# Token blocks of 384 instead of 512 in a fused attention and two-MLP kernel

## The edit

The block is 384 tokens, so there are 12 blocks instead of 9, and an attention unit covers 6 chunks instead of 8. Every buffer, matmul and elementwise operation that was 512 columns wide is 384 wide; the PSUM views are cut to the first 384 columns of a bank. The weights and the fold are as before, and so is the order of the work in a block.

```diff
-TB = 512
+TB = 384
 NB = TOKENS // TB
 LAST = NB - 1
 PAIRS = HEADS // 2
...
-        stats = sb("stats", [P, 2, 3, 8], F32)
+        stats = sb("stats", [P, 2, 3, CB], F32)
...
-        hid = PS[:, 0:4, :]
-        acc = PS[:, 4:8, :]
+        hid = PS[:, 0:4, :TB]
+        acc = PS[:, 4:8, :TB]
         ps_f = PS[:, 4:6, :]
 
-        banks = [[PS[:, 2, :], PS[:, 3, :]], [PS[:, 0, :], PS[:, 1, :]]]
+        banks = [[PS[:, 2, :TB], PS[:, 3, :TB]], [PS[:, 0, :TB], PS[:, 1, :TB]]]
```

## The program it belongs to

```python
# attention: batch 8, heads 8, seq 576, head_dim 64, chunk 64
scores = scale * np.matmul(q_c, k_c.transpose(0, 1, 2, 4, 3))
scores = scores - np.max(scores, axis=-1, keepdims=True)
attn = np.exp(scores)
attn = attn / (np.sum(attn, axis=-1, keepdims=True) + 1e-09)
out = np.matmul(attn, v_c)
# first MLP: w_in 512 x 2048, w_out 2048 x 512
h = x @ w_in
g = h * np.cos(h)
x = g @ w_out
# second MLP: w1, w2 512 x 1024, w3 1024 x 1024, w_out2 1024 x 512
a = x @ w1
b = x @ w2
out = (a * b @ w3) @ w_out2
```

## Baseline

| | us |
|---|---|
| median of the timed runs (1547.71 to 1548.16) | 1547.93 |
| profiled execution, its span | 1541.3 |
| TensorE busy (8112 matmuls) | 1529.2 (99%) |
| weight loads busy | 1250.2 (81%) |
| VectorE busy | 755.1 (49%) |
| ScalarE busy | 645.2 (42%) |
| HBM traffic, mean over the span | 52 GB/s |

### One profiled run, no edit

One profiled execution on the slowest core, in us unless ns is written; L12 is line 12 of the kernel. 1 busy time (PEld: TensorE's weight loads), 2 busy tenths in 40 slices (PEclk: granted clock), 3 DMA queues, 4 the chain that ended last, 5 costly groups with the idle time before them and its releaser, 6 DMA issues.

```text
span 1541.3 us, 21268 instructions
## 1 busy us (share of the span) xinstructions
PE 1529.2 (99%) x8112; PEld 1250.2 (81%) x8112; DVE 755.1 (49%) x1236; ACT 645.2 (42%) x1018; POOL 0.7 (0%) x7
## 2 busy tenths in 40 slices
PE   7999999999999999999999999999999999999999
PEld 5878888888888888888888888888888888888887
DVE  6577666666666666666666675222121212212121
ACT  5665655546555455555555544122121212212121
POOL 0000000000000000000000000000000000000000
PEclk9999999999999999999999999999999999999999
DMA  9622211211102121120110212010110101001000
GB/s 293 203 81 66 83 35 28 61 40 49 41 22 67 27 61 27 34 65 23 33 57 26 69 55 96 1 55 0 54 54 0 54 0 54 32 23 54 0 27 27
DMA packets 38127, 80.12 MB, mean 52 GB/s; under 512 B 3792, under 2 KB 3792, under 8 KB 38096
## 3 DMA queue, kind: packets, MB, share of 16 engines
q1 hardware_dynamic: 36944, 77.61, 16.1%
q10 hardware_dynamic: 1152, 2.10, 0.4%
HBM read 58.72 MB, written 20.97 MB: 52 GB/s over the span
## 4 chain that ended last, share of the span: by engine, by line
PE 96%; DMA 2%; ACT 1%; DVE 1%; issue 0%; SPq 0%; ACTq 0%; DVEq 0%
PE banks L312 31%; PE banks L314 30%; PE banks L313 30%; PE banks L371 2%; PE banks L345 2%; DMA fold_spill<-fold_st 2%; PE banks L355 1%; ACT weights L514 0%; DMA raw<-w_out 0%; DVE weights L729 0%; ACT x_raw L543 0%; ACT fold_st L550 0%; DVE r_buf L813 0%; DVE hidden_parts L729 0%; DVE r_buf L811 0%
## 5 line engine op out<-in xcount | busy, mean ns | idle before, releaser
L312 PE MATMUL banks<-x_parts,weights 128*128 128x512 f32 x1152 | 457.9, 398 | 0.0
L314 PE MATMUL banks<-x_parts,weights 128*128 128x512 f32 x1152 | 448.9, 390 | 0.0
L313 PE MATMUL banks<-x_parts,weights 128*128 128x512 f32 x1152 | 448.9, 390 | 0.0
L312 PE MATMUL banks<-hidden_parts,weights 128*128 128x512 f32 x864 | 337.2, 390 | 0.1
L314 PE MATMUL banks<-hidden_parts,weights 128*128 128x512 f32 x864 | 336.3, 389 | 0.0
L313 PE MATMUL banks<-hidden_parts,weights 128*128 128x512 f32 x864 | 336.3, 389 | 0.0
L312 PEld LDWEIGHTS banks<-x_parts,weights 128*128 128x128 f32 x1152 | 216.3, 188 | 49.8 <-issue 5.5
L861 DVE TENSOR_TENSOR g_buf<-turns,banks 128x512 f32<-128x512 f32 x72 | 49.5, 688 | 418.8 <-ACT turns L682 418.8
L314 PEld LDWEIGHTS banks<-x_parts,weights 128*128 128x128 f32 x1152 | 216.3, 188 | 45.8
L313 PEld LDWEIGHTS banks<-x_parts,weights 128*128 128x128 f32 x1152 | 216.6, 188 | 42.0
L729 DVE TENSOR_TENSOR hidden_parts<-g_buf,hidden_parts 128x512 fp32r<-128x512 f32 x216 | 149.5, 692 | 150.6 <-ACT hidden_parts L514 150.0
(11 more groups left out here) (52 smaller groups left out, 821.3 us busy)
## 6 DMA issues: line engine op xcount, KB each, us to landing
kq_buf<-kq SPq DMA_DIRECT2D x68, 256.0 KB, 3.7
x_spill<-out_st SPq DMA_DIRECT2D x36, 256.0 KB, 2.1
x_raw<-x_spill SPq DMA_DIRECT2D x9, 1024.0 KB, 5.1
outT<-out_st SPq DMA_DIRECT2D x36, 256.0 KB, 2.2
v_buf<-vT SPq DMA_DIRECT2D x34, 256.0 KB, 2.7
raw<-w SPq DMA_DIRECT2D x16, 512.0 KB, 4.1
raw<-w_out SPq DMA_DIRECT2D x12, 512.0 KB, 5.5
raw<-w_in SPq DMA_DIRECT2D x8, 512.0 KB, 5.6
```

The lines of the kernel that those rows point to most:

```text
L312: nc.tensor.matmul(out, w_h, x_h, start=first, stop=False)
L313: nc.tensor.matmul(out, w_h, x_l, start=False, stop=False)
L314: return nc.tensor.matmul(out, w_l, x_h, start=False, stop=last)
```

## A guess before measuring

The prediction took TensorE to bound the whole kernel, with the chain of waits on it for 96% of the span. It summed 1547.9 + 27 + 3 + 12 = 1590 us, 8 in 10 between 1562 and 1628.

## Timing with the edit

New time over old: 1.0346, so slower.

The kernel with blocks of 384 takes 1600.63 us (1599.89 to 1601.37) against 1547.93 us: a ratio of 1.0346, 95% interval 1.0319 to 1.0374. Run again later, unchanged, it took 1599.14 us beside 1544.71 us of the kernel before, 1.0351 (1.0335 to 1.0366). It is 53 to 54 us slower.

A forecast was written before the change was run, and what follows sets the result against it.

The forecast's parts named there:

- Fixed cost of a start: MLP matmuls on TensorE: 8064 of 0.1733 us against 6048 of 0.2266, with 0.0133 us each taken as fixed; +27 us.
- it might have grown with the columns: Strongest way out, MLP matmuls: the 0.0133 us grows with columns and the vector chain keeps up; about 1552 us, no chance given.
- 2.49 us over eleven distances: MLP matmul timeline before the change: eleven starts in a row take 310.63 - 308.14 us, read as 0.2266 us each.
- A weight load stays hidden behind 384 columns: MLP matmuls on TensorE: loads of 128 weight columns, under 0.15 us each, stay hidden behind 384 columns.
- The 0.15 us: Upper bound for one load of 128 weight columns, from four loads taking 0.58 us together.
- the outcome of 1690 us: Other way out, MLP weight loads: a 0.19 us load that isn't hidden gives 1690 us; held unlikely, no number given.
- Entering and leaving attention: Attention on TensorE: twelve more units enter and leave three times each, about +3 us.
- The chain of ScalarE and VectorE: Making of each hidden tile: spare time about gone, softmax, copies and splits together overrun what two banks buffer; +12 us.
- 71 to 79 us per block: Estimated time of the VectorE and ScalarE chain per block of 384, beside 75 us of TensorE.

## Afterwards

### Why the prediction was right

It said 1590 us, 1562 to 1628, slower by over 2%; measured were 1600.6 us. **The main cause is that a matmul costs TensorE a fixed 13.3 ns beside its columns, and the change issues 2016 more of them: 26.9 us of the 53.** TensorE was on the chain of waits for 96% of the kernel before, so next to nothing hides it. The other half is about 14 us of waiting for a ScalarE and VectorE chain without slack, which the forecast had, and about 11 us of attention work on TensorE, which it had too small.

1. *Fixed cost of a start, +27 us, taken as fixed though it might have grown with the columns.* Right. The distance between starts was 0.2267 us at 512 columns and 0.1733 at 384, in both cases the columns at 2.4 GHz and 13.3 ns. At 256 it was 0.120, which fits too, though a weight load needs about as much. With blocks of 512 and one matmul in three cut in two, the same 2016 starts alone cost 32 us; there an extra start took 16.6 ns, and why is open. The Trainium skill, "TensorE: Matmul & The Clock Gate", section "Back-to-back issue gap", has columns / 2.4 + 2.5 ns for an isolated matmul; by that I estimate the starts here at 8064 x 162.5 - 6048 x 215.8 ns, +5 us. For a sustained stream of loads and matmuls the same section states 131 ns at 512 columns. The traces agree with neither: they show 226.7 ns, the columns and 13.3 ns, with these fp32r operands. One slip in the forecast's working: 2.49 us over eleven distances is 0.2264 us, not 0.2266, which would have made the term about 26 us.

2. *A weight load stays hidden behind 384 columns.* Right, but not for the reason given. The 0.15 us was read from the loads before the attention transposes; the MLP's own loads are recorded at 188 ns, longer than the distance of 173, and their rows were 95% busy. By that reading the load would not hide (the outcome of 1690 us that the forecast held unlikely; with its 0.19 us it comes to about 1710, with the recorded 0.188 to 1693). The recorded duration isn't what counts: with 256 columns per matmul the distance still was 120 ns. Only with 128-column pieces did the load show: with the middle matmul of each product cut at 384 + 128 instead of 256 + 256, the same number of matmuls cost 142 us instead of 32. I estimate from that that a load needs about 0.12 us of cover.

3. *Entering and leaving attention, +3 us.* The mis-sized term. A segment is an uninterrupted stretch of attention matmuls of one kind (scores, transposes or attend) between MLP matmuls; the forecast had 36 more of them at 0.08 us. It measured +11.1 us, the difference in attention's share of TensorE's time, waits left out, between the kernels of 384 and 512 with the softmax's exponential replaced by a sine, so that ScalarE switches no tables. With blocks kept at 512 and 95 segments cut in two, one more segment cost 0.28 us in the mean: about 0.35 for scores and attend, next to nothing for transposes. Running the attend of one unit and the scores of the next without MLP matmuls between, in 24 places, won 5.9 us. I had read only one gap per segment; there is one before it, one behind it, and a part within it. By these prices the 36 segments are about 9 us. I estimate the other 2 us from the segments' lengths: the first block's attention runs ahead of the first MLP matmul, and as that block is smaller, 16 score matmuls, 4 transposes and 32 attend matmuls more fall behind it.

4. *The chain of ScalarE and VectorE, +12 us, because its slack runs out.* Right in kind and close in size, the size in part by luck: no sum led from the estimated 71 to 79 us per block to the 12. Replacing the exponential by a sine, which takes the two 1.28 us table loads out of each attention unit, gave back 15 to 17 us at 384 and 1 to 2 us at 512. ScalarE's wait for matmuls fell from 73 to 26 us between 200 and 900 us; vector operations had shrunk to 0.81 and TensorE's matmul to 0.765. It wasn't a slowdown of every step, as a chain of 71 to 79 us beside 75 suggested. TensorE waited at the start of each block: once for the fourth of four input tiles, again at the first softmax. There VectorE made three low parts of the next block's input ahead of the last hidden tile's product; with one ahead and two behind it the kernel took 1592.98 us instead of 1599.14, and the waits for the input tile fell from 6.5 to 0.2 us.

The difference of 58.4 us between the two traces, counted from the first MLP matmul on, is then 26.9 of starts, 11.1 of attention, 14.3 of late table loads (15.1 at 384 less 0.8 at 512), and 6.1 of small gaps and waits that are left without table switches and that I can't assign. The timed difference is 53 to 54. The 4 to 5 us between them stay open: part may be the 2 us of attention that moved behind the first MLP matmul, which the count then has and the whole kernel has not. On average the first MLP matmul came 4.0 us earlier in the five traces with 384 than in the eight with 512, which would close the sum, but the ranges overlap, and the two traces of the kernel after itself started late.

### What to carry to other kernels

Where TensorE is the limit, price a new tile size by the distance between matmul starts at the old one: subtract columns / clock, and multiply what is left by the extra starts. Count as well how often the stream leaves the large matmuls for a stretch of small ones, at about 0.28 us in the mean here; putting two small kinds next to each other saved 0.21 to 0.25 us each time and won 0.4% without touching the tile size. And a smaller tile takes slack from a dependent chain on other engines even when all work shrinks with it, since their fixed parts (0.17 us an operation, 1.28 us a table load) don't; look for the loss at the block's start, where copies and splits pile up.

### What the runs showed of the hardware

- fp32r matmuls of 512, 384 and 256 columns start 226.7, 173.3 and 120 ns apart at a granted clock of 1.00: 13.3 ns, 32 cycles at 2.4 GHz, over the columns in each case (at 256 a load's need of about 120 ns would give the same distance). In a sequence that mixes 512 and 256 columns the extra start cost 16.6 ns.
- A load of 128 weight columns is recorded as 188 ns, but it didn't hold up the stream at 120 ns per matmul; behind a piece of 128 columns (0.067 us) it did. By my estimate it needs about 0.12 us. A load row that is 95% busy (0.188 of 0.173 us, overlapping) was no limit.
- A stretch of small attention matmuls (scores 128 x 128, attend 64 x 64) costs about 0.1 us when entered, 0.1 when left, and 0.15 within, 0.35 us in all; a stretch of transposes cost next to nothing when split (0.02 us). The mean over the three kinds was 0.28 us.
